# Convolution and gated MLP on one core: low weight parts through TensorE, and the later softmax on VectorE in seven chunks

### Which function is being tuned?

```python
# weight_gen (4, 4096, 8, 7), x (4, 4096, 192): softmax over 7 taps, causal convolution per head
w = np.exp(weight_gen - np.max(weight_gen, axis=-1, keepdims=True))
w = w / (np.sum(w, axis=-1, keepdims=True) + 1e-09)
x_pad = np.concatenate([np.zeros((B, 6, D)), x], axis=1)
x_unf = x_pad[:, idx, :].reshape(B, S, K, H, group)      # idx: 7 rows, ending at the token
attn = np.einsum('bshk,bskhg->bshg', w, x_unf).reshape(B * S, D)
# gated MLP, d_ff = 1536, everything float32
g = attn @ w_gate
out = (g * (1.0 / (1.0 + np.exp(-g))) * (attn @ w_val)) @ w_out
```

### What was edited?

- The low parts of the first quarter of the gate and value weights (four pieces of 384 columns) and of all down weights (six pieces) come from TensorE: an identity times the raw weights minus an identity times the high part, summed in PSUM and copied out by ScalarE. TensorE does this ahead of the first transposes.
- GpSimd subtracts only the other 12 pieces, once the first convolution has ended. ScalarE rounds their high parts after the first transposed tile and within group 0.
- The first slabs are loaded by batch, so that the zeroed halo rows are not written by the load.
- The first `split_xt` stands ahead of the second early normalisation.
- The later softmax is done in seven chunks of four groups, one for each turn of a loop whose body is now four groups long (it was two); subtraction and product are on VectorE.

```diff
+LATE_GROUPS = 4
+LATE = (NG - EARLY) // LATE_GROUPS
+MAX_AT, SUB_AT, EXP_AT, SUM_AT, NORM_AT = (0, 6), (0, 9), (1, 2), (1, 6), (1, 9)
...
+DOWN_PIECES = 6
...
-            for a, b in ((1, 113), (113, P)):
-                sp.dma_start(slab[g][a:b, :], shifted[a - 1:b - 1, 0:SLAB])...
+            for b in range(B):
+                a, e = b * BATCH_PARTS + 1, (b + 1) * BATCH_PARTS
+                sp.dma_start(slab[g][a:e, :], shifted[a - 1:e - 1, 0:SLAB])...
...
 # GpSimd
-            for raw, hi, lo in weight_pieces():
-                done += 1
-                pool.wait_ge(weights_hi, done)
-                nc.gpsimd.tensor_tensor(lo, raw, hi, ALU.subtract).then_inc(weights_lo, 1)
...
+            pool.wait_ge(conv_steps, NC)
+            for c in range(1, WC):
+                for raw, hi, lo in up_pieces(c):
+                    done += 1
+                    pool.wait_ge(weights_hi, done)
+                    nc.gpsimd.tensor_tensor(lo, raw, hi, ALU.subtract).then_inc(weights_lo, 1)
...
 # TensorE
+            def difference(n, raw, hi):
+                if n >= BANKS:
+                    pe.wait_ge(first_lo, n - BANKS + 1)
+                acc = diff_ps[n % BANKS]
+                nc.tensor.matmul(acc, ident[:], raw, start=True, stop=False)
+                nc.tensor.matmul(acc, minus[:], hi, start=False, stop=True).then_inc(diff_ready, 1)
+            for n, (raw, hi, _) in enumerate(up_pieces(0)):
+                pe.wait_ge(first_hi, n + 1)
+                difference(n, raw, hi)
+            pe.wait_ge(first_hi, 5)
+            for c in range(DOWN_PIECES):
+                raw, hi, _ = down_piece(c)
+                difference(4 + c, raw, hi)
+            pe.wait_ge(first_lo, PE_PIECES)
             transposes(0, 0)
...
 # ScalarE
+            nc.scalar.mul(minus[:], ident[:], -1.0).then_inc(minus_ready, 1)
...
+            for raw, hi, _ in up_pieces(0):
+                nc.scalar.copy(hi, raw).then_inc(first_hi, 1)
+            for n, (_, _, lo) in enumerate(up_pieces(0)):
+                copy_diff(n, lo)
+            act.wait_ge(down_loaded, 16)
+            nc.scalar.copy(down_w[:, :, 0:D], down_raw[:]).then_inc(first_hi, 1)
+            for c in range(DOWN_PIECES):
+                copy_diff(4 + c, down_piece(c)[2])
...
+            split_xt_hi(act, 0, 0)
+            for n in range(4):
+                up_high(1, n)
...
 # VectorE
+            def late_step(c, at):
+                w, st, spread = softmax_tiles(EARLY + c * LATE_GROUPS, LATE_GROUPS)
+                if at == MAX_AT:
+                    nc.vector.reduce_max(st, w, AX.X).then_inc(late_stat, 1)
+                elif at == SUB_AT:
+                    nc.vector.tensor_tensor(w, w, spread, ALU.subtract).then_inc(late_shifted, 1)
+                elif at == SUM_AT:
+                    nc.vector.reduce_sum(st, w, AX.X)...
+                    nc.vector.tensor_scalar_add(st, st, EPS)...
+                    nc.vector.reciprocal(st, st)...
+                elif at == NORM_AT:
+                    nc.vector.tensor_tensor(w, w, spread, ALU.mult).then_inc(late_probs, 1)
...
+            with dve.Fori(0, TURNS) as it:
+                dve.wait_ge(late_probs, it + 1)
+                for turn in range(BODY):
+                    n = PEELED + turn
+                    group(BODY * it + n, n % 2, 2 * it + n // 2, turn, it + 1)
```

More of the change, by code:

```diff
@@ L71 @@
 EARLY = 4
[L73 to L80, removed]
+LATE_GROUPS = 4
+LATE = (NG - EARLY) // LATE_GROUPS
+MAX_AT, SUB_AT, EXP_AT, SUM_AT, NORM_AT = (0, 6), (0, 9), (1, 2), (1, 6), (1, 9)
 PEELED = 3
+BODY = 4
+TURNS = (NG - 1 - PEELED) // BODY - 1
 WC = 4
 WCOLS = F // WC
-WEIGHTS_FIRST = 13
+DOWN_PIECES = 6
+DOWN_ROWS = MT // DOWN_PIECES
+PE_PIECES = 4 + DOWN_PIECES
+BANKS = 8
 def build(nc, x, weight_gen, w_gate, w_val, w_out, out):
@@ L113, in build @@
         ident = sb("ident", [P, P])
+        minus = sb("minus", [P, P], F32R)
         probs = sb("probs", [P, TPP * H * K])
-        stat = sb("stat", [P, TPP * H])
+        stat = sb("stat", [P, (EARLY + LATE_GROUPS) * GT * H])
         slab = [sb(f"slab{i}", [P, SLAB]) for i in range(2)]
@@ L137, in build @@
         value_ps = [ps[:, i * 512:(i + 1) * 512] for i in (2, 3)]
+        diff_ps = [ps[:, i * 512:i * 512 + WCOLS] for i in range(BANKS)]
         down_ps = ps[:, 4 * 512:8 * 512].rearrange("p (b c) -> p b c", b=GT)
@@ L149, in build @@
         weights_lo = sem("weights_lo")
+        minus_ready = sem("minus_ready")
+        diff_ready = sem("diff_ready")
+        first_hi = sem("first_hi")
+        first_lo = sem("first_lo")
         soft_step = sem("soft_step")
@@ L164, in build @@
         out_free = [sem(f"out_free{i}") for i in range(2)]
-        late_max = sem("late_max")
         late_shifted = sem("late_shifted")
         late_exp = sem("late_exp")
-        late_inverse = sem("late_inverse")
+        late_stat = sem("late_stat")
         late_probs = sem("late_probs")
@@ L177, in slot, with up_piece, up_pieces, down_piece @@
             return n * MT + j
[L179 to L187, removed]
+        def up_piece(c, i, tail):
+            cols = slice(c * WCOLS, (c + 1) * WCOLS)
+            raw, hi, lo = (tail_raw, tail_hi, tail_lo) if tail else (up_raw, up_hi, up_lo)
+            return raw[i][:, cols], hi[i][:, cols], lo[i][:, cols]
+        def up_pieces(c):
+            return [up_piece(c, i, tail) for i in range(2) for tail in (False, True)]
+        def down_piece(c):
+            rows = slice(c * DOWN_ROWS, (c + 1) * DOWN_ROWS)
+            return down_raw[:, rows, :], down_w[:, rows, 0:D], down_w[:, rows, D:2 * D]
         def split_xt_hi(act, g, par):
@@ L208, in softmax_tiles @@
         def softmax_tiles(g, count):
-            rows = slice(g * GT * H, (g + count) * GT * H)
-            w = probs[:, g * GW:(g + count) * GW].rearrange("p (a k) -> p a k", k=K)
-            st = stat[:, rows]
+            w = probs[:, bass.ds(g * GW, count * GW)].rearrange("p (a k) -> p a k", k=K)
+            first = g if isinstance(g, int) and g < EARLY else EARLY
+            st = stat[:, first * GT * H:(first + count) * GT * H]
             spread = st.rearrange("p (a o) -> p a o", o=1).broadcast_to([P, count * GT * H, K])
@@ L236, in early_slab @@
                 back = HALO - g * GT
+                sp.dma_start(slab[g][0:P:BATCH_PARTS, back * D:SLAB],
+                             x_own[0:P:BATCH_PARTS, 0:SLAB - back * D]).then_inc(slab_loaded[g], 16)
                 shifted = x_rows[TPP - back:TOKENS - back, :].rearrange("(p t) d -> p (t d)", t=TPP)
-                for a, b in ((1, 113), (113, P)):
-                    sp.dma_start(slab[g][a:b, :], shifted[a - 1:b - 1, 0:SLAB]).then_inc(slab_loaded[g], 16)
-                sp.dma_start(slab[g][0:1, back * D:SLAB],
-                             x_own[0:1, 0:SLAB - back * D]).then_inc(slab_loaded[g], 16)
+                for b in range(B):
+                    a, e = b * BATCH_PARTS + 1, (b + 1) * BATCH_PARTS
+                    sp.dma_start(slab[g][a:e, :], shifted[a - 1:e - 1, 0:SLAB]).then_inc(slab_loaded[g], 16)
             early_slab(0)
@@ L295, in _ @@
             pool.wait_ge(ident_ready, 1)
-            zeroed = [0]
-            def zero_halo(g, rows, batches):
-                for b in batches:
+            for g in range(2):
+                for b in range(B):
                     p = b * BATCH_PARTS
[L304 to L312, removed]
-            done = 0
-            for raw, hi, lo in weight_pieces():
-                done += 1
-                pool.wait_ge(weights_hi, done)
-                nc.gpsimd.tensor_tensor(lo, raw, hi, ALU.subtract).then_inc(weights_lo, 1)
[L319 to L330, removed]
+                    if g > 0 or b > 0:
+                        pool.wait_ge(halo_zeroed, g * B + b)
+                    nc.gpsimd.memset(slab[g][p:p + 1, 0:(HALO - g * GT) * D], 0.0).then_inc(halo_zeroed, 1)
+            pool.wait_ge(halo_zeroed, 2 * B)
+            pool.wait_ge(conv_steps, NC)
+            done = 0
+            for c in range(1, WC):
+                for raw, hi, lo in up_pieces(c):
+                    if done > 0:
+                        pool.wait_ge(weights_lo, done)
+                    done += 1
+                    pool.wait_ge(weights_hi, done)
+                    nc.gpsimd.tensor_tensor(lo, raw, hi, ALU.subtract).then_inc(weights_lo, 1)
+            pool.wait_ge(weights_lo, done)
         @block.tensor
@@ L359, in up @@
                     c = j * P // WCOLS
-                    pe.wait_ge(weights_lo, 4 * (c + 1) + (c > 0))
+                    if c > 0:
+                        pe.wait_ge(weights_lo, 4 * c)
                 q, b = slot(n, j), bank(par, j)
@@ L381, in down @@
             def down(n, j, first=False):
-                if j == 0 and first:
-                    pe.wait_ge(weights_lo, 5)
-                elif j == 0:
+                if j == 0 and not first:
                     pe.wait_ge(out_copied, n)
@@ L406, in group @@
```

(89 more changed lines are left out.)

### What did one profiled run look like?

One profiled execution on the slowest core, in us unless ns is written; L12 is line 12 of the kernel. 1 busy time (PEld: TensorE's weight loads), 2 busy tenths in 40 slices (PEclk: granted clock), 3 DMA queues, 4 the chain that ended last, 5 costly groups with the idle time before them and its releaser, 6 DMA issues.

```text
span 1400.6 us, 20078 instructions
## 1 busy us (share of the span) xinstructions
PE 1351.4 (96%) x7104; PEld 1182.2 (84%) x7104; DVE 998.3 (71%) x1372; ACT 514.3 (37%) x925; POOL 57.9 (4%) x45
## 2 busy tenths in 40 slices
PE   0988999999999999999999999999999999999998
PEld 0877788888888888888888888888888888888887
DVE  8879976766776766776766776766776766776753
ACT  3344333333333333433333333333333333333332
POOL 7311100000000000000000000000000000000000
PEclk9999999999999999999999999999999999999999
DMA  9000100110100110110110110110110110110000
GB/s 285 32 37 29 40 27 24 40 39 29 39 33 18 39 39 28 39 38 12 39 39 28 39 39 11 39 39 28 39 39 11 39 39 28 39 39 11 11 12 12
DMA packets 13534, 52.21 MB, mean 37 GB/s; under 512 B 1488, under 2 KB 5072, under 8 KB 13392
## 3 DMA queue, kind: packets, MB, share of 16 engines
q1 hardware_dynamic: 13520, 52.04, 11.0%
HBM read 39.45 MB, written 12.58 MB: 37 GB/s over the span
## 4 chain that ended last, share of the span: by engine, by line
PE 93%; DVE 5%; issue 1%; DMA 0%; POOL 0%; ACT 0%; SPq 0%; DVEq 0%; POOLq 0%
PE ps L391 20%; PE ps L369 13%; PE ps L377 12%; PE ps L370 12%; PE ps L373 12%; PE ps L378 12%; PE ps L393 9%; DVE attn L534 2%; DVE hid_lo L558 1%; PE ps L342 1%; DVE prod L529 1%; PE ps L346 0%; DVE hid L596 0%; DMA slab<-in_x 0%; DVE stat L578 0%
## 5 line engine op out<-in xcount | busy, mean ns | idle before, releaser
L596 DVE TENSOR_TENSOR hid<-ps,silu 128x512 f32<-128x512 f32 x384 | 265.2, 691 | 353.5 <-PE ps L378 348.7
L461 ACT ACTIVATE silu<-ps 128x512 f32<-128x512 f32 x384 | 229.7, 598 | 744.7 <-PE ps L378 740.1
L391 PE MATMUL ps<-down_w,hid_hi 128*128 128x384 f32 x1536 | 455.5, 354 | 4.4 <-DVE hid_lo L558 4.2
L393 PE MATMUL ps<-down_w,hid_lo 128*128 128x192 f32 x1536 | 385.5, 251 | 0.0
L369 PE MATMUL ps<-xt_hi,up_hi 128*128 128x512 f32 x768 | 312.7, 407 | 0.6 <-ACT xt_hi L193 0.3
L391 PEld LDWEIGHTS ps<-down_w,hid_hi 128*128 128x128 f32 x1536 | 288.9, 188 | 20.9 <-DVE hid_lo L558 5.9
L393 PEld LDWEIGHTS ps<-down_w,hid_lo 128*128 128x128 f32 x1536 | 292.8, 191 | 14.7
L377 PE MATMUL ps<-xt_tail,tail_hi 128*128 128x512 f32 x768 | 304.0, 396 | 0.1
L370 PE MATMUL ps<-xt_hi,up_lo 128*128 128x512 f32 x768 | 303.1, 395 | 0.0
L373 PE MATMUL ps<-xt_lo,up_hi 128*128 128x512 f32 x768 | 302.7, 394 | 0.3 <-DVE xt_lo L547 0.3
L378 PE MATMUL ps<-xt_tail,tail_lo 128*128 128x512 f32 x768 | 300.1, 391 | 0.0
(11 more groups left out here) (40 smaller groups left out, 347.2 us busy)
## 6 DMA issues: line engine op xcount, KB each, us to landing
slab<-in_x SPq DMA_DIRECT2D x30, 960.0 KB
out<-out_sb SPq DMA_DIRECT2D x32, 384.0 KB, 2.3
probs<-in_weight_gen SPq DMA_DIRECT2D x1, 3136.0 KB, 15.1
slab<-in_x SPq DMA_DIRECT2D x2, 840.0 KB
down_raw<-in_moe_w_out SPq DMA_DIRECT2D x1, 1152.0 KB, 9.9
up_raw<-in_moe_w_gate SPq DMA_DIRECT2D x4, 192.0 KB, 8.8
tail_raw<-in_moe_w_gate SPq DMA_DIRECT2D x8, 96.0 KB, 8.7
up_raw<-in_moe_w_val SPq DMA_DIRECT2D x4, 192.0 KB, 8.5
```

Source lines behind the costliest of these rows:

```text
L391: nc.tensor.matmul(down_ps[:, t, 0:2 * D], hid_hi[j % RING][:, rows], w, start=j == 0, stop=False)
L393: last = nc.tensor.matmul(down_ps[:, t, 0:D], hid_lo[j % RING][:, rows], w[:, 0:D], start=False, stop=j == MT - 1)
L461: nc.scalar.activation(silu[j % 2][:], gate_ps[bank(par, j)], ACT.Silu).then_inc(silu_done, 1)
L596: nc.vector.tensor_tensor(hid[j % RING][:], value_ps[bank(par, j)], silu[j % 2][:], ALU.mult).then_inc(hid_done, 1)
```

### How fast was the old version?

| | |
|---|---|
| Measured time | 1401.66 us |
| Span of the profiled execution | 1400.6 us |
| TensorE matmuls busy | 1351.4 us (96%), 7104 instructions |
| VectorE busy | 998.3 us (71%) |
| ScalarE busy | 514.3 us (37%) |
| GpSimd busy | 57.9 us (4%), 45 instructions |
| Chain that ended last | TensorE 93%, VectorE 5%, issue 1% |

### What was predicted before the run?

TensorE was taken to bound the kernel, with thirty-two groups at 42 us making 1344 of 1400.6 us. Savings of 4 + 3 + 10.5, about 17.5 us, gave a predicted 1384 us, range 1374 to 1394.

### Did it help?

Run time went up by 2.6%.

The changed kernel took 1438.62 us (median of four runs, 1438.15 to 1439.09) against 1402.11 us for the kernel before in the same session: 1.0257 times the time, 95% interval 1.0237 to 1.0276. It is slower, and outside the predicted range.

What follows compares the result with a forecast made beforehand.

Steps and rivals of the forecast that it cites:

- The step that failed: Opening: with GpSimd quiet, thirteen steps of about 0.9 us from about 10 us end near 22; ScalarE's work also to about 22.
- The sum: Whole kernel: 4 us from the earlier first transpose, 3 from a warm TensorE, 10.5 from the late softmax; about 17.5 us won.
- the forecast 28: Opening: TensorE's first transpose starts near 28 us instead of 32.20, 4 us won.
- The rival that was named: Opening and softmax: differences hold the first transpose until 35 us, seven chunks' table loads stall TensorE 2 to 3 us; 1408 us; slower: 0.03.
- the estimate: Opening: a pair of 384-column matmuls costs 1.1 to 1.6 us at the low clock, 0.7 to 0.8 at the high one.
- the six pairs: Opening: six pairs of TensorE matmuls, after ScalarE's work to about 22 us and before the first transpose near 28.
- where 3 were forecast: Opening, 36 to 46 us: TensorE already warm by then, about 3 us won.
- That term: Late softmax, 46 to 200 us: about 17 us lost there, of which 10 to 11 us were expected back.
- a residue: First group: GpSimd's twelve weight pieces still collide with it, so 10 to 11 of about 17 us were expected back.

### Why was the prediction wrong?

**The main cause.** The change loads the first two slabs (the input rows of the first two groups) in pieces of 31 partitions, and a load of 31 rows used a single one of the 16 DMA engines. The DMA share in 9 to 18 us was 0.06, at 26 GB/s, where the kernel before had about 1.0 and 250 to 300 GB/s from 2 to 16 us. Its windows and the start of its first convolution:

```profile
2.00:9.00 7.00, 0.00 (x0) 0.00 (x0) 3.62 (x8) 1.19 (x3) 1.00 (x2) 1.00 1.00 254
9.00:16.00 7.00, 0.00 (x0) 0.00 (x0) 6.26 (x6) 1.96 (x5) 6.17 (x11) 1.00 1.11 302
```

```profile
9.19 0.96 DVE L529 TENSOR_TENSOR attn<-slab,probs 128x768 f32<-128x768 f32 x1 [0.54 <-DMA slab<-in_x]
```

Four such loads are 4 x 31 x 7680 bytes = 952 KB, and at 26 GB/s that is 37 us as an estimate. The slab was there at 42.7 us, 40.7 us after the first of them was issued, against 9.2 us in the kernel before. With each load cut into 16 and 15 rows and nothing else touched, the changed kernel took 1379.73 us in place of 1438.62: these loads cost 58.9 us. Put alone into the kernel before, they cost 58.3 us, and one load of 127 rows in place of its two of 112 and 15 cost it 61.6 us. The Trainium skill ("DMA: Bandwidth & Descriptors", section "Why a DMA increments its semaphore by 16 and not by 1") gives 127 partitions as an example that runs on one engine, and these runs agree. The same page of the Trainium skill ("Specifications") has about 27 GiB/s, which is 29 GB/s, for an engine; the 25 to 28 GB/s here lie just under it.

**The step that failed.** The forecast let the first convolution run "from about 10 us", as in the kernel before, and ScalarE be done with the high half of the down weights at about 22. Both assume that slab and weights arrive when they did before. The sum had no term for the new slab loads, that is, it put them at nothing, and gave no reason. The convolution started at 42.7 us, the first rounding of weights at 44.8, the first transpose at 61.5 in place of the forecast 28. With the loads cut into 16 and 15 rows they came at 10.2, 13.0 and 29.75.

**Why it cost twice.** The second slab is loaded the same way, and the other three quarters of the gate and value weights are issued behind it in the one queue. The second quarter could be rounded only at 89.5 us. In the changed kernel ScalarE has those roundings ahead of its first silu (the activation of a gate tile), so TensorE waited 24.6 us in the first group for a silu whose own input was ready. The first transpose was 31.7 us later than with the cut loads (61.49 - 29.75), and this wait adds 24.6: 56.3 of the 58.9 us. When TensorE came back at 93.2 us, after these 24.6 us of idling, its granted clock was 0.50 (the lower of its two levels, 1.2 and 2.4 GHz): until 98.5 us its first dozen matmuls of 512 columns followed each other at 0.43 us in place of 0.23, which is about 2.5 us more. In the kernel before with these loads alone there are the same two delays: its first transpose came at 64.1 us in place of 32.2, and soon after it TensorE waited 29.5 us, there for the first high part of its input, which ScalarE rounds behind the late weights.

**The rival that was named.** The prediction's way to a slower kernel was float32 differences that hold the first transpose until 35 us, and softmax chunks whose table loads stall TensorE. Neither happened; the forecast of a slower kernel, with its chance of 0.03, came true by another way. With the loads cut, an identity and a minus matmul took 1.6 us a pair where the granted clock was low (0.57 from 22 to 26 us) and 0.82 where it was 1.00, near the estimate (1.1 to 1.6 and 0.7 to 0.8), and the first transpose came at 29.75 us, not 35. Each table load took ScalarE 1.28 us, but TensorE issued 225 matmuls in each of the five stretches of 42 us between 74 and 284 us, and no matmul of that run waited after 33 us.

**What was right.** With the loads cut into 16 and 15 rows, the kernel's 1379.73 us lie inside the predicted 1374 to 1394, below its middle. The gain is 25.2 us by the medians of one session (1404.89 - 1379.73) and 22.6 us by the profiled spans (1400.6 - 1378.0), where 17.5 were summed. The total is nearer than its terms. The convolution and the rounding of the down weights ended at 22.3 us, as forecast, but the six pairs took 6.9 us in place of 6, so the first transpose is 2.45 us earlier than in the kernel before (32.20 - 29.75), not 4. In 36 to 41 us TensorE issues 22 matmuls instead of 12, and 29 instead of 24 in the next 5 us; these 15 are 2.8 us, where 3 were forecast. From 46 to 200 us it issues 826 (151 + 3 x 225) where the kernel before issued 730 (140 + 194 + 191 + 205):

```profile
46.00:74.00 28.00, 26.93 (x140) 22.84 (x138) 27.93 (x26) 8.69 (x15) 9.43 (x3) 1.00 0.11 37
74.00:116.00 42.00, 39.01 (x194) 34.04 (x195) 34.91 (x42) 24.12 (x33) 5.55 (x2) 0.92 0.03 10
116.00:158.00 42.00, 38.16 (x191) 32.61 (x190) 38.63 (x45) 14.60 (x27) 6.25 (x3) 0.96 0.10 33
158.00:200.00 42.00, 38.63 (x205) 33.36 (x204) 34.55 (x45) 14.60 (x27) 2.94 (x1) 1.00 0.09 33
```

Those 96 matmuls at 42 us for 225 are 17.9 us, where 10 to 11 were forecast. That term was set too low: the forecast left a residue for GpSimd's twelve subtractions beside the first group. Beside them VectorE's products took 1.77 us in place of 0.96, but TensorE stayed busy for all of the 28 us from 46 to 74. No run has the chunks alone, so how much of the 17.9 us is owed to the shorter VectorE steps and how much to GpSimd's absence is open.

### What carries over to other kernels?

A diff that only "splits a load" has to be priced like any other: count the rows of each piece, and keep them a multiple of 16, or at least divisible by a number near it. Here 31 and 127 rows each ran on one engine, while 112, 16 and 15 rows were fast. That the 15 rows did not share one engine can be reckoned: four such loads at 0.29 us a row would have taken it 17 us, as an estimate, and with the loads cut the slab was there 8.3 us after the first issue. A slow load near the head of a queue also delays all that stands behind it, so look at which load each engine's first instruction waits for, and at the DMA share of the opening, before costing the arithmetic. And an engine that rounds later weights ahead of its work in the loop turns a late load into a stall of the loop.

### What was not expected of the hardware?

- While one DMA engine had a backlog, SyncE's issues grew long: the load of 127 rows held it for 17.96 us, and a load of 128 x 384 weights behind four loads of 31 rows for 8.84 us, where the same issue takes 0.38 with the loads cut. The weights' loads, which the kernel before brought at a DMA share of about 1.0, were thus held up at their issue too, and in the changed kernel the share stayed between 0.06 and 0.3 from 2 to 30 us. Why the issue waits is not shown.
- Where the DMA share was 0.06 to 0.07, one engine's worth, it moved 25 to 28 GB/s, in three kernels (the changed one, and the one before with loads of 31 and of 127 rows).
